# Weight placement, an early first quarter of w_out and the waits at the seam between attention and MLP

### What is the reference?

```
# 1. attention: batch 4, heads 8, seq 576, head_dim 64
scores = q @ k^T / 8 + bias(position MLP: log1p distances -> 32 relu -> 8 heads)
attn   = softmax(scores);  x = (attn @ v) laid out as [2304 tokens, 512]
# 2. dense MLP
h = x @ w_in                                   # [2304, 2048]
g = maximum(h, 0) + alpha * minimum(h, 0)
x = g @ w_out                                  # [2304, 512]
# 3. soft mixture of 8 experts, 4 slots each
logits = x @ phi;  d = softmax over tokens;  c = softmax over slots
slot_out[e] = relu((d.T @ x)[e] @ w1[e]) @ w2[e];  out = c @ slot_out
```

### Which lines change?

The raw quarters of w_out, w_out_hi's quarters and the expert tiles over them get other slots (`IN_HIGH_AT` is the order that w_in_hi had). The load of w_out's quarter 0 moves to the end of the attention part of SyncE's program, ahead of the last unit's inverse stores, behind a wait for the last split of q and k. VectorE's `over_wait` goes. On ScalarE, `over_wait` and the `take_sums` of turn (16, 3) move into the MLP's first chunk behind tile 1, a wait for `scored` comes before its first split, and w_in's splits in chunk 0 move from even to odd f.

```diff
+IN_HIGH_AT, OUT_HIGH_AT, OUT_LOW_AT = (3, 2, 1, 0), (1, 0, 2, 3), (2, 0, 1, 3)
...
     def load_out(self, sp, w_out, q):
-        sp.dma_start(self.out_raw[:, q], w_out.rearrange("(f p) d -> p f d", p=P)[:, 4 * q:4 * (q + 1), :]
+        sp.dma_start(self.out_raw[:, OUT_LOW_AT[q]], w_out.rearrange("(f p) d -> p f d", p=P)[:, 4 * q:4 * (q + 1), :]
                      ).then_inc(self.out_raw_in[q], 16)
...
     def out_tile(self, part, f):
-        return part[:, f // 4, f % 4, :]
+        q = (OUT_HIGH_AT if part is self.out_hi else OUT_LOW_AT)[f // 4]
+        return part[:, q, f % 4, :]
...
     def out_pair(self, part, k):
-        return part[:, k // 2, 2 * (k % 2):2 * (k % 2 + 1), :]
+        q = (OUT_HIGH_AT if part is self.out_hi else OUT_LOW_AT)[k // 2]
+        return part[:, q, 2 * (k % 2):2 * (k % 2 + 1), :]
...
 def expert_tile(weights, i, k):
-    return weights[i][:, 3 - k if i == 2 else k]
+    order = {1: OUT_LOW_AT, 2: IN_HIGH_AT, 3: OUT_HIGH_AT}
+    return weights[i][:, order[i][k] if i in order else k]
...
@@ AttentionStage.sync
+        sp.wait_ge(ak.k_made, UNITS)
+        sp.wait_ge(ak.q_made, UNITS)
+        weights.load_out(sp, d.w_out, 0)
         store_inverses(UNITS - 1)
         inverses_wait(UNITS)
@@ MlpStage.sync
         attention.over_wait(sp)
-        for q in range(QUARTERS):
+        for q in range(1, QUARTERS):
             weights.load_out(sp, d.w_out, q)
@@ MlpStage.vector
         dve.wait_ge(keep.alpha_in, 16)
-        attention.over_wait(dve)
@@ MlpStage.scalar
             for f in range(F_TILES):
+                if m == 0 and f == 0:
+                    act.wait_ge(attention.scored, ALL_TILES)
                 if m == 0 and f % 2 == 0:
                     weights.high_out(act, f // 2)
                 high(m, f)
-                if m == 0 and f % 2 == 0 and f // 2 + 2 < STAGES:
+                if m == 0 and f == 1:
+                    attention.scalar_step(act, keep, UNITS, PAIRS - 1)
+                    attention.over_wait(act)
+                if m == 0 and f % 2 == 1 and f // 2 + 2 < STAGES:
                     weights.high_in(act, f // 2 + 2)
@@ program, scalar
-                        attention.scalar_step(act, keep, u, p)
+                        if (u, p) != (UNITS, PAIRS - 1):
+                            attention.scalar_step(act, keep, u, p)
...
-                attention.over_wait(act)
-                mlp.scalar(act, keep, weights)
+                mlp.scalar(act, keep, weights, attention)
```

More of the change, by code:

```diff
@@ L155, in load_out @@
     def load_out(self, sp, w_out, q):
-        sp.dma_start(self.out_raw[:, q], w_out.rearrange("(f p) d -> p f d", p=P)[:, 4 * q:4 * (q + 1), :]
+        sp.dma_start(self.out_raw[:, OUT_LOW_AT[q]], w_out.rearrange("(f p) d -> p f d", p=P)[:, 4 * q:4 * (q + 1), :]
                      ).then_inc(self.out_raw_in[q], 16)
     def in_tile(self, part, f, kt):
-        q = f // 4 if part is self.in_lo else QUARTERS - 1 - f // 4
+        q = f // 4 if part is self.in_lo else IN_HIGH_AT[f // 4]
         return part[:, q, kt, P * (f % 4):P * (f % 4 + 1)]
     def out_tile(self, part, f):
-        return part[:, f // 4, f % 4, :]
+        q = (OUT_HIGH_AT if part is self.out_hi else OUT_LOW_AT)[f // 4]
+        return part[:, q, f % 4, :]
     def in_pair(self, part, k):
-        q = QUARTERS - 1 - k // 2 if part is self.in_hi else k // 2
+        q = IN_HIGH_AT[k // 2] if part is self.in_hi else k // 2
         return part[:, q, :, 2 * P * (k % 2):2 * P * (k % 2 + 1)]
     def out_pair(self, part, k):
-        return part[:, k // 2, 2 * (k % 2):2 * (k % 2 + 1), :]
+        q = (OUT_HIGH_AT if part is self.out_hi else OUT_LOW_AT)[k // 2]
+        return part[:, q, 2 * (k % 2):2 * (k % 2 + 1), :]
     def high_in(self, act, k):
@@ L906, in tensor, with vector @@
                     self.output(pe, weights, m, f - 2)
-    def vector(self, dve, keep, weights, attention):
+    def vector(self, dve, keep, weights):
         def activate(m, f):
@@ L946, in vector, with scalar @@
         move(CHUNKS - 1, 1)
-    def scalar(self, act, keep, weights):
+    def scalar(self, act, keep, weights, attention):
         def high(m, f):
@@ L1558, in _ @@
                             low_x(dve, keep, 0)
-                mlp.vector(dve, keep, weights, attention)
+                mlp.vector(dve, keep, weights)
             @block.scalar
```

### What did one profiled run look like?

One profiled execution on the slowest core, in us unless ns is written; L12 is line 12 of the kernel. 1 busy time (PEld: TensorE's weight loads), 2 busy tenths in 40 slices (PEclk: granted clock), 3 DMA queues, 4 the chain that ended last, 5 costly groups with the idle time before them and its releaser, 6 DMA issues. The chain is left out here.

```text
span 862.8 us, 13354 instructions
## 1 busy us (share of the span) xinstructions
PE 813.0 (94%) x5116; PEld 621.1 (72%) x5116; DVE 472.2 (55%) x935; ACT 330.5 (38%) x654; POOL 148.0 (17%) x76
## 2 busy tenths in 40 slices
PE   6998999999999999599999999999999999997877
PEld 1224777777777777499999899899899899953334
DVE  6887676667666776466543443444443443444213
ACT  5887656565655665233211211211111111152212
POOL 0610553354345450020100100100010000000000
PEclk9999999999999999899999999999999999997985
DMA  6997725335235220440010010010000037740997
GB/s 176 367 332 249 289 100 168 137 107 170 87 131 188 88 62 1 164 105 1 2 35 1 1 37 1 1 36 1 1 1 1 1 98 245 282 156 24 363 349 264
DMA packets 55863, 104.01 MB, mean 121 GB/s; under 512 B 6584, under 2 KB 22840, under 8 KB 53752
## 3 DMA queue, kind: packets, MB, share of 16 engines
q1 hardware_dynamic: 55800, 103.15, 35.9%
HBM read 87.73 MB, written 15.41 MB: 120 GB/s over the span
## 5 line engine op out<-in xcount | busy, mean ns | idle before, releaser
L913 DVE TENSOR_SCALAR neg<-h,alpha 128x384 f32<-128x384 f32 x96 | 59.4, 618 | 197.3 <-PE h L878 191.8
L953 ACT ACTIVATE g_hi<-g 128x384 fp32r<-128x384 f32 x96 | 50.4, 525 | 301.1 <-DVE g L917 301.1
L878 PE MATMUL h<-x_hi,w_in_hi 128*128 128x384 f32 x384 | 129.9, 338 | 0.9 <-DVE nmax L735 0.9
L878 PE MATMUL h<-x_lo,w_in_hi 128*128 128x384 f32 x384 | 129.1, 336 | 0.0
L878 PE MATMUL h<-x_hi,w_in_lo 128*128 128x384 f32 x384 | 129.1, 336 | 0.0
L893 PE MATMUL y<-w_out_hi,g_hi 128*128 128x512 f32 x288 | 113.3, 393 | 9.4 <-DVE g_lo L923 9.4
L784 ACT ACTIVATE prob<-prob,nmax 128x576 f32<-128x576 f32 x128 | 98.4, 769 | 58.2 <-DVE nmax L735 57.9
L893 PE MATMUL y<-w_out_hi,g_lo 128*128 128x512 f32 x288 | 112.9, 392 | 0.0
L893 PE MATMUL y<-w_out_lo,g_hi 128*128 128x512 f32 x288 | 112.8, 392 | 0.0
L735 DVE CUSTOM_DVE_ANT_0 prob<-scores,bias 128x576 f32<-128x576 f32 x128 | 93.0, 755 | 30.3 <-PE scores L658 23.5
L658 PE MATMUL scores<-k_hi,q_st 128*128 128x288 f32 x336 | 98.0, 317 | 5.4 <-DVE nmax L735 4.7
(11 more groups left out here) (133 smaller groups left out, 1142.3 us busy)
## 6 DMA issues: line engine op xcount, KB each, us to landing
expert_weights<-moe_w_dram SPq DMA_DIRECT2D x24, 1024.0 KB, 7.7
qk_raw<-qk_dram SPq DMA_DIRECT2D x16, 1184.0 KB, 7.0
bias_rows<-out_sb SPq DMA_DIRECT2D x40, 256.0 KB, 5.0
expert_weights<-moe_w_dram SPq DMA_DIRECT2D x16, 512.0 KB, 8.7
x_buf<-table_dram SPq DMA_DIRECT2D x20, 256.0 KB, 5.0
v<-v_dram SPq DMA_DIRECT2D x16, 320.0 KB, 3.0
bias<-bias_rows SPq DMA_DIRECT2D x16, 288.0 KB, 3.5
x_raw<-inverses SPq DMA_DIRECT2D x12, 384.0 KB, 5.1
```

The costliest lines, as they stand in the source:

```text
L878: last = pe.matmul(self.h[n % 3][:, 0:MLP_CHUNK], weights.in_tile(part, f, kt), x[:, kt, :], start=kt == 0 and x is keep.x_hi and part is ...
L913: dve.tensor_scalar(self.neg[n % 2][:], bank, 0.0, keep.alpha[:, f:f + 1], ALU.min, ALU.mult).then_inc(self.neg_made, 1)
L953: act.activation(self.g_hi[n % 3][:], self.g[n % 2][:], ACT.Copy).then_inc(self.g_hi_made, 1)
```

### How fast was the old version?

| | |
|---|---|
| median of 3 runs | 861.39 us (861.28 to 862.7) |
| profiled execution, whole | 864.61 us |
| its span | 862.8 us |
| TensorE busy (matmul) | 813.0 us, 94% |
| VectorE, ScalarE, GpSimd busy | 472.2, 330.5, 148.0 us |
| mean granted clock of TensorE | 0.971 of 2.4 GHz |
| attention ends, MLP's first output starts | 355.5 us, 364.9 us |

### What happened to the run time?

The kernel now needs 1.1% less time.

Four executions of the changed kernel took 850.5, 851.68, 854.47 and 855.23 us, median 853.08. Beside them the kernel before had a median of 862.05 (861.28 to 863.3). The ratio is 0.9893, 95% interval 0.9858 to 0.9928: 9 us less, give or take 3. The forecast was 850.2, range 848.9 to 852.5. The sign was right, the time lies 0.6 us above the range. Measured again later, five executions had a median of 852.28 and eleven of the kernel before 864.71: 0.9857 (0.9834 to 0.9879), 12.4 us less.

What follows compares the result with a forecast made beforehand. TensorE, busy 94%, bounds the kernel; time is won only where it waits or is clocked low. Idling 9.43 less new stall 0.32 plus half clock 2.16 gives 11.27; less collision 0.1, 11.2: 861.39 to 850.2 us, range 848.9 to 852.5.

Steps and rivals of the forecast that it cites:

- Placing: New slots for w_out's quarters and the expert tiles: same bytes and shapes, no added instruction, cost 0.
- First quarter: SyncE's early load of w_out's first quarter: issued near 332.7, there at 338, wanted only after 347.27; cost 0.
- g_lo(0): VectorE's first g_lo between attention and MLP: starts at 353.45, made by 354.0, 1.5 us early for TensorE.
- Output(0): First output matmuls of the MLP on TensorE: start at 355.49, directly after attention's last sum, instead of 364.92.
- hidden(4): MLP's hidden matmuls of tile 4 on TensorE: start at 361.97 instead of 373.24, 11.27 us less.
- The half clock: TensorE's 1.2 GHz stretch behind the idling after attention: its loss of 2.16 us goes along with the idling.
- The stall before output(1): TensorE waits for g_lo(1), which VectorE makes only after ScalarE's w_in split: a new stall of 0.32 us.
- split, w_out_lo, neg, g, g_lo: ScalarE and VectorE steps before the first output matmul: split 347.7 to 348.7, VectorE from 350.07, done at 354.0.
- rival of a late ScalarE: First w_out split only behind the sums at 355.59: output(0) 4.9 us earlier, about 855.5 us; chance 0.05.
- the late collision: GpSimd's chunk 1 product, starting at 370.3, delays VectorE's subtraction in tile 5's round: 0.1 us, bounds 0 and 0.7.
- from the profiled execution to the median: Whole time: profiled 864.61 would become 853.4; the median, 3.2 below, was forecast as 861.39 - 11.2 = 850.2.
- a us either way: Tail of the kernel: its clock, mean 0.77, can shift by a us either way; no term in the sum.

Runs made afterwards that it cites:

- filling the idle stretch: Kernel before plus 54 extra matmuls in TensorE's idle time between attention's last sum and output(0); median 861.01 us, ratio 0.9951.
- the early quarter alone: Kernel before with new slots and w_out's first quarter loaded early, VectorE and ScalarE still waiting for attention's end; median 857.78 us, ratio 0.9905.
- Held back: Changed kernel with GpSimd's scaling of x for chunk 1 waiting until w_in_lo's fifth pair is made; last attention sum to experts' first transpose 393.10 us.
- the tight round undone: Changed kernel with w_in's chunk 0 splits on ScalarE in even tiles again, except the first; last attention sum to experts' first transpose 392.99 us.
- placing alone: Kernel before with only the new slots of w_out's quarters and the expert tiles; ratio 0.9997 (0.9977 to 1.0016).
- the waits alone: Changed kernel with all of w_out loaded after attention again, keeping new slots and dropped and moved waits; ratio 0.9989 to the kernel before.

### Why was the prediction wrong, step by step?

**Right, by its own marks.** Placing: 0 (0.9997, within 0.002). First quarter at 332.92, there long before ScalarE's split at 347.77. g_lo(0) at 353.70 against 353.45. Output(0) 0.64 behind the last sum against 0.66. hidden(4) 7.21 behind it against 7.14: of the 11.27 us forecast for the seam 11.20 were there. The half clock went with the idling and did not come back: 1.00 from 355.5 to 420, and filling the idle stretch showed it to be worth 2.0. The stall before output(1), 0.32 in the forecast, was worth 0.2 when it was taken away. The chain "split, w_out_lo, neg, g, g_lo" was priced right to 0.1 us in the run with the early quarter alone, which is also nearly the forecast's rival of a late ScalarE: output(0) 5.1 us earlier as against 4.9, though with 1.7 us of clock loss and not half of 2.16.

**Mis-sized: the late collision.** The step said 0.1 us, bounds 0 to 0.7. From hidden(4) to the experts the kernel before took 385.72, the changed one 386.62 and 386.45: 0.9 and 0.7, of which 0.60 and 0.45 are the stall itself. Held back or with the tight round undone, it is 0.16 and 0.06. The mechanism was the one named; GpSimd came 0.7 us later than I placed it, since one quarter less brought 2.0 us and not 2.7, and so almost at once before the subtraction, which is the far end of the bounds. This size alone would have left the forecast inside its range (861.39 - 10.4 = 851.0). The step also compared with a kernel before that is free of the stall; both its traces are, but the run with placing alone had 0.82. By the rule of the Trainium skill, "SBUF — State Buffer", section "Who interferes with whom", the loser waits for the whole instruction; the trace agrees, with 3.2 us of holding in 4.43.

**The step that failed: from the profiled execution to the median.** The text had 853.4 for the profiled execution and then went over to "The runs' median is 861.39, 3.2 below it; I forecast the median". It treated 3.2 us as a constant between a profiled run and a timed one. It is no such thing: 72 further executions give the kernel before medians of 864.7 to 865.4, and the 3.2 are about the distance between its two tails (861.8 at clock 0.979, mostly 865 to 866 at 0.971 to 0.973). By their times, the three runs had been of the rare one. Taken against the execution that was profiled, the same sum gives 853.4, and 853.08 was measured. That they are so near is luck: 853.08 is the middle between two executions with a good tail (850.5, 851.68) and two with a bad one (854.47, 855.23), and no execution of the four lies there. In the same place the tail was allowed "a us either way"; its clock moves the time by 4. Between executions with a good tail (nine of the kernel before, mean 861.8; the four of the changed kernel at clock 0.985 and 0.986, mean 851.4) the change is worth 10.4 us, as the middle says.

**Not in any step.** The medians of the repetition differ by 12.4, 2 more than the middle holds; it goes with good tails being more frequent in the changed kernel (4 of 9 in all) than before (9 of 72). The seam's clock may shift the chances of the tail's; shown is only that the two go together in these runs.

### What carries over to other kernels?

Where one engine's idle stretch is ended by a chain, the parts of a change that shorten it don't add up: here the load alone gave 4.6 us, the waits alone 0, both 10.3. Price a part by what is late next. And before a sum of small terms is turned into a time, ask which execution it belongs to: the trace's own time and clock stand beside the median, and a difference of several us between them that the clock explains is spread, not an offset. To test such a change, compare the stretch it touches between two marks of the trace, and not the whole: in two kernels traced twice it repeated within 0.2 us, while whole times spread over several.

### What was not expected of the hardware?

- TensorE's clock fell to 0.50 after 4.33 us of idling too (early quarter alone), when TensorE was already at work again, and the loss was 1.7 us; after 9.4 to 9.6 us it was 1.9 to 2.7. Single stalls of 0.45 to 0.82 us in the MLP left it at 1.00.
- A VectorE instruction with two SBUF inputs that started 0.17 us behind GpSimd's product took 4.43 us instead of 1.22, and 3.76 instead of 0.55 in another run. Those with an input in PSUM kept their time beside it (0.62 and 0.56).
- In the last 30 us, where TensorE waits for 0.5 to 1.7 us at a time, the same ten us of the tail had a granted clock of 0.84 and 0.57 in two executions of the changed kernel and 0.50 in one of the kernel before. Between such executions a kernel of 860 us differs by 4.
